# Recurrent attention and two MLPs: Y's stores on another queue, with neighbouring heads side by side

**Profiler page.** One profiled execution on the slowest core, in us unless ns is written; L12 is line 12 of the kernel. 1 busy time (PEld: TensorE's weight loads), 2 busy tenths in 40 slices (PEclk: granted clock), 3 DMA queues, 4 the chain that ended last, 5 costly groups with the idle time before them and its releaser, 6 DMA issues.

```text
span 1088.7 us, 32682 instructions
## 1 busy us (share of the span) xinstructions
PE 908.6 (83%) x14557; PEld 648.7 (60%) x14557; DVE 490.2 (45%) x999; ACT 318.6 (29%) x560; POOL 61.7 (6%) x76
## 2 busy tenths in 40 slices
PE   4277788667686527999999999699999999999998
PEld 4266677666576426777777777444555546455564
DVE  3996677677783161222222222266344261523400
ACT  1213232323233201332332322255233251523300
POOL 1000000000000001111111110410010100000000
PEclk9955555657655657999999999899999999999999
DMA  9668888776758653785786670310010100000000
GB/s 248 164 182 221 232 212 242 203 208 193 223 168 245 190 208 126 295 302 208 302 305 238 257 278 23 95 36 1 16 44 8 51 1 23 8 15 15 8 23 30
DMA packets 107980, 159.13 MB, mean 146 GB/s; under 512 B 35440, under 2 KB 94832, under 8 KB 103360
## 3 DMA queue, kind: packets, MB, share of 16 engines
q1 hardware_dynamic: 98848, 133.84, 39.2%
q0 software_dynamic: 3520, 10.82, 3.6%
q10 hardware_dynamic: 5472, 12.39, 3.1%
HBM read 163.49 MB, written 40.70 MB: 188 GB/s over the span
## 4 chain that ended last, share of the span: by engine, by line
PE 66%; DVE 10%; DMA 8%; SPq 7%; issue 6%; ACT 2%; POOL 0%; ACTq 0%; DVEq 0%
PE bank L530 17%; PE s_bank L545 11%; PE s_bank L499 10%; PE bank L488 7%; PE bank L545 6%; DMA W<-w_parts 3%; DMA x_homes<-x_rows 3%; SPq L270 3%; PE bank L369 2%; SPq L263 2%; PE bank L357 2%; DVE prod L784 2%; DVE T_inst L787 2%; PE bank L406 2%; PE bank L402 2%
## 5 line engine op out<-in xcount | busy, mean ns | idle before, releaser
L530 PE MATMUL bank<-xT,WI 128*128 128x512 f16 x864 | 189.8, 381 | 1.1 <-DVE xT L990 1.1
L530 PEld LDWEIGHTS bank<-xT,WI 128*128 128x128 f16 x864 | 83.8, 98 | 104.8 <-DVE g L999 4.6
L499 PE MATMUL s_bank<-W,hT 128*128 128x384 f16 x744 | 126.0, 326 | 11.8 <-DVE hT L973 9.4
L488 PE MATMUL bank<-xsT,W 128*128 128x128 f16 x2232 | 131.9, 221 | 1.8 <-issue 1.2
L488 PEld LDWEIGHTS bank<-xsT,W 128*128 128x128 f16 x2232 | 129.2, 99 | 3.2 <-issue 1.9
L545 PE MATMUL s_bank<-WO,gT 128*128 128x384 f16 x768 | 126.9, 326 | 0.0
L499 PEld LDWEIGHTS s_bank<-W,hT 128*128 128x128 f16 x744 | 71.1, 98 | 57.6 <-issue 10.7
L545 PEld LDWEIGHTS s_bank<-WO,gT 128*128 128x128 f16 x768 | 75.2, 98 | 49.0
L1001 DVE TENSOR_TENSOR gT<-g,gT 128x512 f16<-128x512 f32 x96 | 66.4, 692 | 65.7 <-ACT gT L702 65.7
L702 ACT CAST gT<-g 128x512 f16<-128x512 f32 x96 | 59.3, 618 | 83.3 <-DVE g L999 83.3
L999 DVE TENSOR_TENSOR g<-bank,sig 128x512 f32<-128x512 f32 x96 | 65.6, 683 | 32.6 <-ACT sig L698 32.6
(11 more groups left out here) (132 smaller groups left out, 864.9 us busy)
## 6 DMA issues: line engine op xcount, KB each, us to landing
W<-w_parts SPq DMA_DIRECT2D x62, 1536.0 KB
stage<-in_w SPq DMA_DIRECT2D x128, 192.0 KB, 3.5
w_parts<-parts SPq DMA_DIRECT2D x128, 192.0 KB, 2.9
KQ<-in_kq SPq DMA_DIRECT2D x48, 192.0 KB, 6.0
KV<-in_kv SPq DMA_DIRECT2D x24, 384.0 KB, 6.3
y_sorted<-ys ACTq DMA_DIRECT2D x31, 192.0 KB, 4.0
x_rows<-Y_sb SPq DMA_DIRECT2D x96, 48.0 KB, 2.9
x_homes<-x_rows SPq DMA_DIRECT2D x24, 192.0 KB, 4.4
```

The source lines that it names most:

```text
L488: m = pe.matmul(b[:, f_ * P:(f_ + 1) * P], w1h(j % NW, pw)[:, kd, fi * P:(fi + 1) * P], xsT[:, j % 2, px, kd * P:(kd + 1) * P], start=(kd ...
L499: m = pe.matmul(b[:, 0:DM], hT[:, j % 2, ph, fi * P:(fi + 1) * P], w2h(j % NW, pw)[:, fi, :], start=(fi == 0 and t == 0), stop=(fi == KF - ...
L530: m = pe.matmul(bank[2 + t % 3][:], wi(pw)[:, kd, fi * P:(fi + 1) * P], xT[:, n % 2, px, kd], start=(kd == 0 and i == 0), stop=(kd == KD - ...
```

**Timings so far.**

- median of 3 runs: 1088.68 us (1083.81 to 1088.82)
- profiled execution, time / span: 1090.45 us / 1088.7 us
- busy in the span: PE, DVE, ACT, POOL: 908.6, 490.2, 318.6, 61.7 us
- 60 to 360 us (recurrence): PE, DVE, ACT busy: 218.7, 210.9, 92.4 us
- DMA share and granted clock, 60 to 120 us: 0.83 and 0.53
- expert stage begins; dense MLP begins: about 415 us; about 690 us

**Computes.**

```python
for t in range(S):                       # B=4, H=8, S=768, D=48
    y[:, :, t] = einsum('bhd,bhde->bhe', q[:, :, t], state)
    v_old = einsum('bhde,bhd->bhe', state, k_n[:, :, t])
    state = state + beta_t * einsum('bhd,bhe->bhde', k_n[:, :, t], v[:, :, t] - v_old)
x = y.transpose(0, 2, 1, 3).reshape(B * S, H * D)          # 3072 x 384
idx = argmax(x @ w_gate)                 # 8 experts; gate_w: the softmax's value there
out[idx == e] = gate_w * (relu(x[idx == e] @ w1[e]) @ w2[e])   # F = 1024
h = out @ w_in                           # 384 x 2048
return (h * sigmoid(h)) @ w_out
```

**Change tried.** Head h of a batch goes to quarter h // 2 instead of h % 4, in all the inputs' layouts, so each row of a quarter's Y is one strip of 96 fp32 values per batch instead of two of 48. ScalarE issues Y's stores in place of SyncE. Each load of expert weights becomes four loads of a quarter of the columns. In the routing the one-hot and the two constant matrices that it is multiplied with become fp16, and a token's slot is found by rounding instead of comparing with all slots.

```diff
-        x_v = x_dram.rearrange("(s b) m -> s (b m)", b=B).rearrange("s (g j d) -> j s g d", j=HQ, d=D)
+        x_v = x_dram.rearrange("(s b) (j e) -> j s b e", b=B, j=HQ)
@@ sync
-            def store_y(c):
-                sp.wait_ge(y_out, c + 1)
-                for j in range(HQ):
-                    sp.dma_start(x_v[j, c * C:(c + 1) * C], Y_sb[rows(j), c % 2]).then_inc(x_store[c % 2], 16)
...
-                if c:
-                    store_y(c - 1)
                 for i in low_pieces(c):
                     store_parts(i)
-            store_y(NC - 1)
...
-                sp.dma_start(W16[:, j % NW, layer].rearrange("p s m -> p (s m)").unsqueeze(1),
-                             w16_e[:, bass.ds(expert, 1), layer, :], **how).then_inc(w_load[layer][j % NW], 16)
+                dst = W16[:, j % NW, layer].rearrange("p s m -> p (s m)").unsqueeze(1)
+                for s_ in range(NS):
+                    at = slice(s_ * 2 * HW // NS, (s_ + 1) * 2 * HW // NS)
+                    sp.dma_start(dst[:, :, at], w16_e[:, bass.ds(expert, 1), layer, at], **how).then_inc(w_load[layer][j % NW], 16)
@@ tensor
-            for k_ in range(NT - 2, NT):
-                logits(k_ - 1)
-                turn_rows(k_)
+            logits(NT - 3)
+            turn_rows(NT - 2)
+            logits(NT - 2)
+            turn_rows(NT - 1)
             logits(NT - 1)
...
-            pe.matmul(bank[0][:, 0:NT * E], upper[:], flat, start=True, stop=True).then_inc(rt_pe, 1)
-            pe.matmul(bank[1][:, 0:NT * E], ones[:], flat, start=True, stop=True).then_inc(rt_pe, 1)
+            pe.wait_ge(halved, 2)
+            pe.matmul(bank[0][:, 0:NT * E], upper16[:], flat, start=True, stop=True).then_inc(rt_pe, 1)
+            pe.matmul(bank[1][:, 0:NT * E], ones16[:], flat, start=True, stop=True).then_inc(rt_pe, 1)
...
@@ scalar
+            def store_y(c):
+                act.wait_ge(y_out, c + 1)
+                for j in range(HQ):
+                    act.dma_start(x_v[j, c * C:(c + 1) * C], Y_sb[rows(j), c % 2].rearrange("t (b g) d -> t b (g d)", b=B)).then_inc(x_store[c % 2], 16)
...
                 if c + 1 < NC:
                     copy_s(c)
+                if c:
+                    store_y(c - 1)
...
             take_y(NC - 1)
+            store_y(NC - 1)
@@ vector
-            dve.tensor_scalar(at_row[:], pos[:], 1.0 / P, None, ALU.mult).then_inc(rt_dve, 1)
+            dve.tensor_scalar(at_row[:], pos[:], 1.0 / P, -(P - 1) / (2 * P), ALU.mult, ALU.add).then_inc(rt_dve, 1)
             dve.wait_ge(rt_dve, 24)
-            dve.tensor_tensor(in_slot[:], wide(at_row[:], IS, 2), wide(jota, IS, 1), ALU.is_ge).then_inc(rt_dve, 1)
+            dve.tensor_scalar(at_slot[:], at_row[:], ROUND, None, ALU.add).then_inc(rt_dve, 1)
             dve.wait_ge(rt_dve, 25)
-            dve.tensor_reduce(at_slot[:], in_slot[:], AX_X, ALU.add).then_inc(rt_dve, 1)
-            dve.wait_ge(rt_dve, 26)
-            dve.tensor_scalar(at_slot[:], at_slot[:], -1.0, None, ALU.add).then_inc(rt_dve, 1)
+            dve.tensor_scalar(at_slot[:], at_slot[:], -ROUND, None, ALU.add).then_inc(rt_dve, 2)
@@ inputs
-    heads = lambda a: a.reshape(B, H // HQ, HQ // 2, 2, NC, C, D)
-    turned = lambda a: heads(a).transpose(4, 3, 6, 2, 0, 1, 5).reshape(NC, 2, D, 2, G, C)
+    heads = lambda a: a.reshape(B, HQ // 2, 2, H // HQ, NC, C, D)
+    turned = lambda a: heads(a).transpose(4, 2, 6, 1, 0, 3, 5).reshape(NC, 2, D, 2, G, C)
```

More of the change, by code:

```diff
@@ L17 @@
 SX, SW = 2.0 ** 6, 2.0 ** 6
+ROUND = 1.5 * 2.0 ** 23
 SFX, SFW = 2.0 ** 10, 2.0 ** 5
@@ L73, in build @@
         iota = sb("iota", [P, P])
+        ones16 = sb("ones16", [P, P], F16)
+        upper16 = sb("upper16", [P, P], F16)
         index = sb("index", [P, 1])
@@ L111, in build @@
             first = sbm("first", [P, NT, E])
-            onehot = sbm("onehot", [P, NT, E])
+            onehot = sbm("onehot", [P, NT, E], F16)
             rev = sbm("rev", [P, E])
@@ L177, in build @@
         exp_done = sem("exp_done")
+        halved = sem("halved")
         l_copied, slots_ready = sem("l_copied"), sem("slots_ready")
@@ L478, in _ @@
                 pe.wait_ge(xs_lo, j + 1)
-                pe.wait_ge(w_load[0][j % NW], 16 * (j // NW + 1))
+                pe.wait_ge(w_load[0][j % NW], 16 * NS * (j // NW + 1))
                 for h in range(2):
@@ L491, in _ @@
                 b = bank[6 + j % 2]
-                pe.wait_ge(w_load[1][j % NW], 16 * (j // NW + 1))
+                pe.wait_ge(w_load[1][j % NW], 16 * NS * (j // NW + 1))
                 if j >= 2:
@@ L1051, in _ @@
                 pool.wait_ge(parts_store[i], all_parts(i))
+            pool.tensor_copy(ones16[:], ones[:]).then_inc(halved, 1)
+            pool.tensor_copy(upper16[:], upper[:]).then_inc(halved, 1)
             pool.memset(keep[:], 1.0).then_inc(rt_pool, 1)
@@ L1084 @@
     G, NC, IB = B * H // HQ, S // C, P // (B * H)
-    heads = lambda a: a.reshape(B, H // HQ, HQ // 2, 2, NC, C, D)
-    turned = lambda a: heads(a).transpose(4, 3, 6, 2, 0, 1, 5).reshape(NC, 2, D, 2, G, C)
-    straight = lambda a: heads(a).transpose(2, 3, 5, 4, 0, 1, 6).reshape(P, NC, G, D)
+    heads = lambda a: a.reshape(B, HQ // 2, 2, H // HQ, NC, C, D)
+    turned = lambda a: heads(a).transpose(4, 2, 6, 1, 0, 3, 5).reshape(NC, 2, D, 2, G, C)
+    straight = lambda a: heads(a).transpose(1, 2, 5, 4, 0, 3, 6).reshape(P, NC, G, D)
     by_rows = lambda a: a.reshape(*a.shape[:-2], -1, P, a.shape[-1]).swapaxes(-3, -2).reshape(*a.shape[:-2], P, -1)
@@ L1093 @@
         "in_kv": np.stack([straight(k), straight(v)], axis=2).reshape(P, NC, -1),
-        "in_beta": beta.reshape(B, H // HQ, HQ, NC // IB, IB, C).transpose(2, 4, 0, 1, 3, 5).reshape(P, NC // IB, C),
+        "in_beta": beta.reshape(B, HQ, H // HQ, NC // IB, IB, C).transpose(1, 4, 0, 2, 3, 5).reshape(P, NC // IB, C),
         "in_w_gate": by_rows(inputs["moe_w_gate"]).reshape(P, DM // P, E),
```

**Forecast.** In the recurrence SyncE's queue was taken as a bound beside TensorE. Gains of 9.5 + 7 + 4 + 2.5 = 23 us were to bring 1088.7 us to about 1065 us, 8 in 10 between 1045 and 1080 us.

**Effect.** New time over old: 0.9912, so faster.

The changed kernel takes 1076.49 us in the median of 20 runs (1071.36 to 1084.84), the kernel before 1085.77 us in 20 runs beside them (1082.61 to 1090.04): a ratio of 0.9912, 95% interval 0.9895 to 0.993. That is about 9.6 us faster, where 23 us were forecast. A ratio can differ by a thousandth from the quotient of the two medians, and one later execution of the changed kernel that ran in a slower state, at 1078.87 us, is left out of it. The profiled execution took 1077.12 us, its span is 1075.4 us.

The account below looks back on a forecast made before the run.

Parts of the forecast that it names:

- the price of Y's packets: Recurrence: halving Y's 24,576 packets, at the queue's mean 69 ns, frees about 53 us of all 16 engines.
- The strips: Recurrence: 384-byte strips halve Y's packets; a third of the x_homes waits goes, 7 us, and TensorE gaps, 4 us.
- The issue gaps: Recurrence: a tenth of TensorE's "issue" gaps in the chain, about 42 us, goes with the halved packets, 4 us.
- The queue: Recurrence: Y's 96 store issues leave SyncE, so L277's 3.5% of the stretch, 9.5 us, leaves the chain.
- ScalarE hides the issues: Recurrence: ScalarE, busy 17 of 60 us, issues Y's stores after the state's copy, while TensorE has about 5 us of work.
- The routing: Routing: three operations of 2.04 us become two of 0.18 us, fp16 one-hot products save perhaps 0.8 us; 2.5 us in all.
- Expert weights in four pieces: Expert weight loads: same bytes moved; three exposed waits of about 12 us stay unchanged, within a few us either way.

**Why the prediction was wrong.**

The forecast was 1065 us, from four gains: 9.5 us for Y's issues leaving SyncE's queue, 7 us of waits for reloaded rows and 4 us of TensorE's issue gaps for the halved packets, and 2.5 us in the routing. The kernel came to 1076.49 us, inside the stated range of 1045 to 1080 us, but only 9.6 us below the kernel before, whose median was 1085.77 us in 20 runs where the forecast had started from 1088.7 us. The main cause of that gain is the move of Y's stores to ScalarE's queue, which alone made the kernel before 6.9 us faster (ratio 0.9936, 0.9904 to 0.9968); the routing gave 2.6 us by the profiles. What was missing is the gain from wider strips: the step that failed is the price of Y's packets, 53 us of each DMA engine in the forecast and about 5 us in the runs.

**The strips, 11 of the 23 us: mis-sized, about 0.** The changed kernel with 192-byte strips stood at a ratio of 0.992, with 384-byte strips at 0.9912 and, in a second set of runs, 0.9896: 0.9 and 2.6 us, each uncertain by about 5 us, so 11 us are not in them. The prediction priced 12,288 packets at the mean time of all packets in SyncE's queue, 69 ns, and got 53 us of each of the 16 engines. That mean is made by wide packets: in the trace of the kernel before, 4,096 packets of 12,288 bytes took 498 ns each in the mean, while Y's 192-byte packets took 16.5 ns. Measured by ScalarE's queue with strips of either width, 5.9% of 1072.3 us against 5.4% of 1075.4 us, the halving freed 5 us of each engine, a tenth. The packets' own times in these two traces agree: 24,576 of 192 bytes at 17.7 ns are 27.1 us of each engine, 12,288 of 384 bytes at 28.7 ns are 22.1 us. The DMA share in the recurrence was 0.75 before and 0.75 after. The Trainium skill, "DMA: Bandwidth & Descriptors", section "Specifications", gives 512 bytes as the least transfer for line rate; both widths lie below that, and no run here stored Y in wider strips.

**The issue gaps, 4 of those 11 us: none gained.** Within the recurrence TensorE's issue gaps, idle time in which it waited for nothing that the profile names, summed to 59.5 us before, and to 75.5 and 63.1 us in two profiles of the changed kernel. Nor did they grow by rule: with the queue moved alone they were 62.2 us, with 192-byte strips 59.7 us.

**The queue, 9.5 us: right in kind, smaller in the middle.** Moved alone it gave 6.9 us (3.5 to 10.4 us), and put back in the changed kernel it took 5.6 us away; 9.5 us is still inside the first interval. That SyncE's queue was a bound is right, but by more than its issues: with Y's stores in it the queue stood 23.2 us until ScalarE had copied Y, with all later loads behind it (us in total, times, longest):

```profile
SPq L277 <- ACT Y_sb L588: 23.2, 13, 3.2
```

About 3 us of the gain lie behind the loop: from Y's last product to the last logits, kernels with Y on SyncE's queue took 13.7 to 15.2 us, with Y on ScalarE's 10.5 to 11.7 us, since the last reload no longer stands behind stores of weights. The rest lies in the loop, where the waits for reloaded rows fell from 21.0 to 4.7 and 8.0 us; with the queue moved alone, in narrow strips, they were 7.4 us, so the queue removes them without the strips. With the queue put back under wide strips they were 10.4 us, but there TensorE waited 12.1 us for ScalarE's copy of U, which is the same queue by another way: ScalarE also splits the weights, in program order with its copies, and stood 14.7 to 20.9 us for their loads in the three kernels with Y on SyncE's queue, at most 2.8 us in those with Y on its own. Both waits of TensorE together were 26.3 us before and 22.5 us with the queue put back, and 8.8 to 12.1 us in the four kernels with Y on ScalarE's queue and all their loads.

**A chain's shares are not gains.** SyncE's lines held 16.9% of the chain between 150 and 420 us, but TensorE was right behind. Its busy time and issue gaps came to 293.6 us of the 321.8 us recurrence before, to 292.6 us with the change in its second profile (305.4 us in the first), to 296.6 us with the queue moved alone and to 285.9 us with the queue put back. These sums count from 52 us and are up to 2 us short. So in the kernel before about 28 us could go, and waits removed came back in part. When the kernel before turned its rows one chunk later, all 21.0 us of waits for them in the loop went, yet the time fell by 6.8 us: TensorE's waits for the copy of U rose from 5.3 to 14.3 us, and the stretch behind the loop from 13.7 to 15.2 us. Of the former, 5.12 us followed on 9.87 us in which ScalarE stood for a load of weights in SyncE's queue, so that queue held TensorE up by another way.

**ScalarE hides the issues: right.** An issue took 622 ns there, 609 ns on SyncE. ScalarE holds 2% of the chain before and after, and TensorE's waits for its copies in the recurrence went from 7.1 to 5.9 us.

**The routing, 2.5 us: right.** From the last logits to the first gather 20.0 us became 17.4 us; all three kernels with the old routing took 20.0 us, all five with the new one 17.4 us.

**Expert weights in four pieces, forecast without effect: not settled.** The chain held three exposed waits of 11.7 to 12.1 us before, and two of 9.4 and 9.1 us and one of 11.1 us in two profiles of the changed kernel. But with the old loads of one piece the queue-alone kernel held two, and the changed kernel with narrow strips held three, of 9.5 to 12.2 us. Their number varies between executions, and the edit was not run alone. From the first product on gathered rows to the end, five kernels with four pieces took 673.0 to 678.9 us and three with one piece 671.6 to 673.9 us, so if it did anything there it cost a little.

**What the issue gaps are.** They mostly recur after 127 or 254 products, as in this timeline of TensorE in the changed kernel (start, us, line, count, and the idle time before), with a row of its page below:

```profile
212.66 0.57 PE L389 MATMUL s_bank<-U_sb,KV 32*48 32x48 f32 x15 [3.26 <-issue]
213.16 1.45 PE L423 MATMUL bank<-wg,XT 128*128 128x8 f32 x6
214.46 0.88 PE L413 MATMUL bank<-ident,x_homes 128*128 128x128 f32 x3
215.27 1.51 PE L367 MATMUL bank<-S_sb,KQ 48*32 48x48 f32 x64
216.56 1.50 PE L400 MATMUL bank<-S_sb,KQ 48*32 48x48 f32 x64
217.98 0.96 PE L404 MATMUL bank<-U_sb,P_sb 32*32 32x48 f32 x64
218.77 0.60 PE L378 MATMUL bank<-X_sb,Tt 32*32 32x48 f32 x38
221.64 0.79 PE L378 MATMUL bank<-X_sb,Tt 32*32 32x48 f32 x26 [2.27 <-issue]
...
q8 instruction: 114, 1.87, 0.7%
```

Between the two gaps lie 15 + 6 + 3 + 64 + 64 + 64 + 38 = 254 products, each with its weight load. The Trainium skill, "Runtime: NRT & Kernel Launch", section "Instruction fetch mechanics", tells of instructions streamed in blocks of 16 KiB, 256 of them, and calls the cost of crossing one mostly hidden. The spacing agrees with such blocks: 254 products and as many weight loads are 508 instructions. The cost here is not hidden, at 57 to 75 us of a recurrence of some 310 us, and the traces show that the fetch is what TensorE waits for, though no run changed the fetch by itself. Queue q8 moved 114 packets of 16,384 bytes, one for about 255 of TensorE's 29,110 products and weight loads. In the eight traces all 315 gaps over 0.5 us in the recurrence end 0.8 to 1.8 us after such a packet has landed, the middle half of them 1.32 to 1.48 us after; the packets come every 4.5 us in the mean, and waits with another cause end anywhere between two of them. In the timeline, packets land at 211.37 and 220.20 us and TensorE goes on at 212.66 and 221.64 us. Why a block comes too late stays open: without 112 weight loads the DMA share fell from 0.75 to 0.57, and the gaps to 55.8 us only.

**What to carry to other kernels.**

Price a packet by what its own size costs, from a queue that carries little else, and not by the mean of a queue that also moves wide ones. Before adding up the shares of a chain, add the busy time and the own gaps of the engine that would come next: what is left of the stretch is the most that removed waits can give. A store whose reload is awaited is best issued from a queue where it does not stand behind bulk traffic, and where the wait for its data does not hold up loads that others await; here that was worth 6.9 us for the move alone.

**What the runs showed that was not expected.**

TensorE's waits for its own instructions, mostly 1 to 3 us each, are as large as 18 to 24% of the recurrence. One profile can mislead by 7 us in this stretch: counted from the same product, the changed kernel's recurrence took 316.3 us in one execution and 309.7 us in another. And in the run with less DMA traffic TensorE's granted clock was 0.69 in the recurrence and its busy time 220.7 us, against 0.60 and 229.5 us. That the traffic did it is not shown: with the rows turned a chunk later the clock was 0.65 at a DMA share of 0.76, and the busy time 234.9 us.
